# Tile 0's sum split one slot later, and two units that swap PSUM banks and order, in a fused FFT and two-layer MLP kernel

**Trace summary.** The page is one execution under the profiler, slowest core; times in us unless marked ns, Lnnn a source line. Parts: engine busy times, 40 slices in busy tenths (PEclk is TensorE's granted clock), DMA queues, the critical chain, the costliest instruction groups (busy, mean ns, idle before and its releaser), DMA issues.

```text
span 1028.7 us, 17737 instructions
## 1 busy us (share of the span) xinstructions
PE 1006.0 (98%) x6008; PEld 881.2 (86%) x6008; DVE 779.4 (76%) x1502; ACT 512.9 (50%) x920; POOL 231.6 (23%) x184
## 2 busy tenths in 40 slices
PE   7799899999999999999999999999999999999997
PEld 3576788888888888888888888888888888889997
DVE  1599788877877877877887787787787787787654
ACT  4365555544544544544544554554454454454443
POOL 1000122222222222222222222222222222223210
PEclk9799999999999999999999999999999999999999
DMA  9852210200200010010020010020020020010000
GB/s 277 259 167 72 87 63 6 52 2 1 45 12 0 18 38 0 5 51 0 5 51 0 5 51 0 5 51 0 5 51 0 4 52 0 0 25 1 2 21 16
DMA packets 25099, 38.62 MB, mean 38 GB/s; under 512 B 3327, under 2 KB 16522, under 8 KB 25070
## 3 DMA queue, kind: packets, MB, share of 16 engines
q1 hardware_dynamic: 25070, 38.25, 13.3%
HBM read 25.76 MB, written 12.47 MB: 37 GB/s over the span
## 4 chain that ended last, share of the span: by engine, by line
PE 96%; DVE 2%; DMA 1%; ACT 1%; issue 0%; SPq 0%; ACTq 0%
PE p_h L417 25%; PE p_y2a L417 14%; PE p_y2b L417 14%; PE p_eo L417 13%; PE p_y1a L417 13%; PE p_y1b L417 13%; PE p_so L417 2%; PE p_se L417 1%; DMA wo_raw<-w_out 0%; DMA x_raw<-x 0%; DVE g_lo L831 0%; DVE h L864 0%; ACT s L642 0%; DVE h L891 0%; SPq L265 0%
## 5 line engine op out<-in xcount | busy, mean ns | idle before, releaser
L395 POOL TENSOR_TENSOR g_lo<-g,g_hi 128x512 fp32r<-128x512 f32 x176 | 227.8, 1294 | 756.5 <-DVE g_lo L831 754.5
L712 ACT ACTIVATE g<-p_h 128x512 f32<-128x512 f32 (+1 forms) x184 | 109.1, 593 | 260.2 <-PE p_h L417 260.2
L859 DVE SCALAR_TENSOR_TENSOR e_full<-xm,w1m,p_eo 128x256 f32<-128x256 f32 x183 | 87.9, 480 | 180.9 <-PE p_eo L417 180.6
L719 ACT CAST g_hi<-g 128x512 fp32r<-128x512 f32 (+1 forms) x192 | 117.6, 613 | 181.7 <-DVE g L837 181.7
L891 DVE SCALAR_TENSOR_TENSOR h<-a,h 128x512 f32<-128x512 f32 (+1 forms) x192 | 157.1, 818 | 0.0
L417 PE MATMUL p_h<-y_hi,wi_hi 128*128 128x512 f32 (+1 forms) x368 | 144.1, 392 | 0.8 <-ACT y_hi L745 0.8
L703 ACT ACTIVATE a<-h,half 128x512 f32<-128x512 f32 (+1 forms) x192 | 136.9, 713 | 15.7 <-DVE h L882 15.7
L417 PE MATMUL p_h<-y_hi,wi_lo 128*128 128x512 f32 (+1 forms) x368 | 143.7, 390 | 0.0
L417 PE MATMUL p_h<-y_lo,wi_hi 128*128 128x512 f32 (+1 forms) x368 | 142.4, 392 | 0.0
L837 DVE TENSOR_TENSOR g<-p_h,g 128x512 f32<-128x512 f32 (+1 forms) x184 | 124.9, 679 | 8.7 <-ACT g L712 7.8
L864 DVE TENSOR_TENSOR h<-h,a 128x512 f32<-128x512 f32 (+1 forms) x192 | 129.7, 675 | 1.8 <-ACT a L703 1.8
(11 more groups left out here) (119 smaller groups left out, 2120.7 us busy)
## 6 DMA issues: line engine op xcount, KB each, us to landing
stage_scratch<-s SPq DMA_DIRECT2D x16, 384.0 KB, 4.5
z<-stage_scratch SPq DMA_DIRECT2D x24, 256.0 KB, 3.4
out<-y_out SPq DMA_DIRECT2D x46, 128.0 KB, 2.3
x_raw<-x SPq DMA_DIRECT2D x16, 320.0 KB
tw<-twid SPq DMA_DIRECT2D x24, 128.0 KB, 3.3
wi_raw<-w_in SPq DMA_DIRECT2D x4, 512.0 KB, 6.0
wo_raw<-w_out SPq DMA_DIRECT2D x4, 512.0 KB, 8.9
wraw<-w_in SPq DMA_DIRECT2D x4, 512.0 KB, 4.2
```

The costliest lines, as they stand in the source:

```text
L395: nc.gpsimd.tensor_tensor(g2_lo[l2 % 2][:, 0:w], g2[l2 % 2][:, 0:w], f32(g2_hi[l2 % 2][:, 0:w]), ALU.subtract).then_inc(g2_lo_done, 1)
L712: nc.scalar.mul(g2[n2 % 2][:, 0:w], h2_bank(n2)[:, 0:w], 0.01).then_inc(leak_done, 1)
L719: nc.scalar.copy(g2_hi[n2 % 2][:, 0:w], g2[n2 % 2][:, 0:w]).then_inc(g2_hi_done, 1)
L859: nc.vector.scalar_tensor_tensor(e_full[n % 2][:], xm[:], w1m[:, f:f + 1], eo_bank(n)[:, 0:PAIRS], ALU.mult, ALU.add).then_inc(e_done, 1)
```

**Starting point.**

| What | Value |
|---|---|
| Time, median of 3 runs (lowest to highest) | 1028.73 us (1028.61 to 1030.07) |
| The profiled execution: its own time, its span | 1030.49 us, 1028.7 us |
| Busy: TensorE, VectorE, ScalarE, GpSimd | 98%, 76%, 50%, 23% |
| Mean of ScalarE's leaky (L712), split g2_hi (L719), relu (L703) | 593, 613, 713 ns |
| Mean of VectorE's maximum (L837), top (L864), g_lo (L831) | 679, 675, 675 ns |
| The chain of work that ended last | 96% TensorE, 2% VectorE, 1% DMA, 1% ScalarE |

**Computes.**

```python
X = np.fft.fft(np.fft.fft(x, axis=1), axis=2).real      # x: (2, 3008, 256)
x = X.reshape(6016, 256)
h = x @ w_in                                            # (6016, 2048)
g = np.where(h >= 1, h, np.where(h <= -1, 0, (h + 1) ** 2 / 4))
x = g @ w_out                                           # first MLP
h = x @ w_in2
return np.maximum(0.01 * h, h) @ w_out2                 # second MLP
```

**Change tried.** Tile 0's split is moved from the end of slot 18 to slot 19, behind VectorE's halves of unit 18; the later tiles' splits stay where they were. hidden1(19) moves to p_h2 and is issued ahead of hidden2(0), which moves to p_eo. In slot 16 sum1 is issued ahead of hidden1. The splits of the second MLP's weights that stood in slots 19 to 30 are one slot later.

```diff
-W2_SLOT = {15: 0, 17: 1, 19: 2, 21: 3, 23: 4, 25: 5, 27: 6, 29: 7}
+W2_SLOT = {15: 0, 17: 1, 20: 2, 22: 3, 24: 4, 26: 5, 28: 6, 30: 7}
...
         def eo_bank(n):
-            return p_h2 if n < LAG_A2 and n % 2 == 1 else p_eo
+            return p_h2 if n <= LAG_A2 and n % 2 == 1 else p_eo
 
         def h2_bank(n2):
-            return p_eo if n2 > UNITS - FB and n2 % 2 == 1 else p_h2
+            return p_eo if n2 == 0 or n2 > UNITS - FB and n2 % 2 == 1 else p_h2
...
# TensorE, hidden2
-                    if n2 == 0:
-                        pe.wait_ge(h1_done, LAG_A2 - 1)
+                    if n2 <= 1 and isinstance(j, int):
+                        pe.wait_ge(h1_done, LAG_A2 + n2)
...
# TensorE, hidden1
-                    if 1 < g < LAG_A2:
+                    if 1 < g <= LAG_A2:
                         pe.wait_ge(h1_done, g - 1)
-                    elif g >= LAG_A2:
+                    elif g > LAG_A2:
                         pe.wait_ge(h1_done, g + FB * j)
+                    if g == LAG_A2 + 1:
+                        pe.wait_ge(g2_done, 1)
...
# TensorE, slot
-                if g <= LAG_A2:
+                if g == FB:
+                    sum1(g, j)
+                    hidden1(g, j)
+                elif g <= LAG_A2:
+                    hidden1(g, j)
                     hidden2(g, j)
-                    hidden1(g, j)
...
# ScalarE, slot (split_y1 holds the waits and the two copies that stood here)
+                if g == LAG_A2:
+                    split_y1(0, 0)
                 if 0 <= n2 < UNITS:
                     leaky(n2, j)
-                if g % FB == 2 and FB < g < UNITS + FB:
...
+                if g % FB == 2 and LAG_A2 < g < UNITS + FB:
+                    split_y1(g // FB - 1, j)
...
# VectorE, slot, behind the halves of unit g-1 (split_y1 holds the two subtractions)
+                if g == LAG_A2:
+                    split_y1(0, 0)
                 if 0 <= n2 < UNITS:
                     maximum(n2, j)
...
-                if g % FB == 2 and FB < g < UNITS + FB:
...
+                if g % FB == 2 and LAG_A2 < g < UNITS + FB:
+                    split_y1(g // FB - 1, j)
```

More of the change, by code:

```diff
@@ L719, in split_g2, with split_y1 @@
                 nc.scalar.copy(g2_hi[n2 % 2][:, 0:w], g2[n2 % 2][:, 0:w]).then_inc(g2_hi_done, 1)
+            def split_y1(tile, j):
+                act.wait_ge(b1_done, FB * (tile + 1 + j))
+                if tile > 0:
+                    act.wait_ge(a2_done, FB * (tile + j))
+                for d in range(2):
+                    w = cols2(tile * FB)
+                    nc.scalar.copy(y1_hi[:, d, 0:w], p_y1[d][:, 0:w]).then_inc(y1_hi_done, 1)
             def slot(g, j):
@@ L847, in split_g2, with split_y1 @@
                                         ALU.subtract).then_inc(g2_lo_done, 1)
+            def split_y1(tile, j):
+                for d in range(2):
+                    dve.wait_ge(y1_hi_done, 2 * (tile + j) + d + 1)
+                    w = cols2(tile * FB)
+                    nc.vector.tensor_tensor(y1_lo[:, d, 0:w], p_y1[d][:, 0:w], f32(y1_hi[:, d, 0:w]),
+                                            ALU.subtract).then_inc(y1_lo_done, 1)
             def slot(g, j):
```

**Outcome.** The edit hardly moved the run time (+0.35%).

The kernel after takes 1034.35 us (median of 6 runs, 1033.24 to 1034.64); the kernel before, timed again beside it, 1030.39 us (6 runs, 1028.61 to 1031.65). The ratio is 1.0035 with a 95% interval of 1.0025 to 1.0046: slower by 3.6 us by the ratio (1030.39 x 0.0035), between 2.6 and 4.7 us; the medians differ by 3.96 us. Single runs of the kernel before lie between 1028.05 and 1032.35 us (27 more runs), the longer ones at a lower mean granted clock (0.988 against 0.992), and every run of the kernel after is longer than all of them. The spans of the two profiled executions differ by 3.1 us.

The account below looks back on a forecast made before the run. The prediction took TensorE (98% busy) to bound the kernel, with VectorE the limit before slot 19. It summed +0.4 us for the start and +1.5 for the clock, less a little overlap, to +1.7: 1030.4 us, range 1028.0 to 1032.0.

Parts of the forecast that it names:

- VectorE's chain: Slots 19 and 20: unit 18's halves done at 106.9 us, hidden2(0) ends near 109.6, then 4.7 us until hidden2(1) near 114.3.
- the term of 0.4 us for the later start: At hidden2(1): it starts near 114.3 us instead of 113.90, adding 0.4 us.
- the term for the clock: At hidden2(1): about 3 us of new idle time ahead lowers the clock; half speed for 3 us adds 1.5 us.
- "a little" taken off for overlap: In the sum of start and clock terms: a little less where the chain overlaps, leaving +1.7 us.
- "buys nothing": Slot 16's new order: it only shortens TensorE waits in front of a saturated VectorE, so no gain.

**Why the prediction was right in direction and too small.**

The main cause of the loss: hidden1(19), the first product of unit 19, now fills the PSUM bank that hidden2(1), the second MLP's first product of unit 1, writes next. So TensorE waits 3.24 us ahead of hidden2(1) for VectorE's halves of unit 19, which empty the bank and stand in VectorE's order behind the maximum of unit 0, and then it runs at half clock for 5.3 us. Before the change hidden2(1) started 0.49 us earlier, without a wait and at full clock. With the swap kept for good, so that hidden2(1) needs only the maximum of unit 0, and everything else as changed, the kernel took 1028.52 us against 1030.12 before the change (0.9987), where the whole change had given 1.0035.

- VectorE's chain was forecast right. Unit 18's halves were put at 106.9 us (measured 106.71), the end of hidden2(0) at 109.6 (its slot's next matmuls start at 109.51), the start of hidden2(1) at 114.3 (114.39), so the term of 0.4 us for the later start held (0.49).
- The failed step is the term for the clock: "half speed for 3 us costs 1.5 us". Three microseconds is about the length of the low stretch that the kernel before had behind its own 2.4 us wait, the only one that the prediction's rows showed. Measured, the low clock lasted from 114.39 to about 119.7 us, and the time from hidden2(1) to hidden2(2) was 7.53 us instead of 4.92: 2.61 us lost instead of 1.5. With matmuls added that fill the gap, that time was 5.03 us, the clock stayed at 1.00 and the kernel took 1031.56 us; that shows the gap as the cause of the low clock here. The Trainium skill, "Perfetto Trace Analysis", section "Matmul Optimizations", says that the matmul engine scales its power with its use, so that matmuls should run back to back; the trace agrees, with a granted clock of 0.50 behind the gap and 1.00 with the gap filled.
- The sum then had "a little" taken off for overlap (0.2 us), which no row bore out: 0.49 + 2.61 = 3.10 us is all there in the spans. The timed difference, 3.6 us (2.6 to 4.7), agrees within its interval.
- The absolute time missed the range (1034.35 against 1028.0 to 1032.0) also because the forecast was added to 1028.73 us, the median of the three first runs of the kernel before, where the six of the comparison gave 1030.39.
- The prediction held that sum1 ahead of hidden1 in slot 16 "buys nothing", since VectorE is saturated ahead of 104 us. That was wrong: put into the kernel before alone, this order made it faster by 2.4 us (0.9977). VectorE is full up to the end of slot 18, but then it waited 2.13 us for tile 0's sum, which TensorE finished late: hidden1(16) had waited 0.67 and 1.09 us with the sum's matmuls behind it, and the clock then was 0.58 and 0.57 up to 100 us. With the new order the sum ends earlier, VectorE's wait shrinks to 0.17 us, and the clock stays at 1.00. Most of the gain goes with the clock: the kernel before took 1031.28 us in the 11 of 27 runs with a mean granted clock of 0.988 and 1028.55 in the 11 at 0.992, while the reordered one, at 0.991 to 0.993 in all ten, took 1027.92. So the change as a whole holds a part that gains by itself and that the swap more than gives back. How much of it acts within the changed kernel, where the split is not the next thing that VectorE does, was not run.
- Of the parts not run alone, the moved weight splits and the late split stay open; with both in place and the swap kept for good the kernel was 1.3 us faster than before the change, so they aren't where the 3.6 us went.

**What to carry to other kernels.**

When a group of matmuls changes its PSUM bank for one turn, follow that bank to its next writer: the reader that the next writer waits for can come several engine steps later than the old one. The Trainium skill, "Perfetto Trace Analysis", section "Matmuls", advises rotating independent matmul groups through banks so that emptying one overlaps the next; here two successive hidden2 groups in one bank were faster by 4.9 us (0.9987 against 1.0035) than in two, because the second bank still held a unit whose reader came late in VectorE's order. Price an idle gap of a busy TensorE twice, once as time and once as the low clock that can follow it. Here the second was the larger, 2.61 us against 0.49, but it does not follow every gap: one of 2.35 us left the clock at 1.00. And run each part of a mixed change alone, since one part can gain what another loses.

**What the runs showed of the hardware that was not expected.**

The length of the low clock behind a wait varied within one execution: in the kernel after, some 2.7 us behind the wait of 2.54 us (106.82 to 109.5), and some 5.3 us behind the one of 3.24 us (114.39 to 119.7).

Two waits of the same length had different ends. The 2.36 us ahead of hidden1(19) in the kernel before were followed by a clock of 0.50; the 2.35 us ahead of the same matmuls, with only slot 16's order changed, left it at 1.00. Ahead of them TensorE had run at 0.58 and 0.57 in the kernel before (96 to 98 and 98 to 100 us), and at 1.00 in the other. No run shows whether that decides it.
